# Attention in three pieces of space, g in 20 slots, two loads of w_out in mid-run

### What does this kernel compute?

```python
for c in range(768 // 32):                      # attention, 4 batches, 8 heads of 64
    keys = [8 memory keys, keys c*32-16 .. c*32+40]
    out[c] = softmax(q_c @ keys.T / 8) @ values
x = out.reshape(3072, 512)
h = x @ w_in                                    # 512 -> 2048
x = (h * sigmoid(h)) @ w_out                    # 2048 -> 512
logits = x @ phi                                # 32 slots, 4 for each of 8 experts
slot_input = softmax(logits, axis=0).T @ x      # over the tokens
slot_out[e] = relu(slot_input[e] @ w1[e]) @ w2[e]
out = softmax(logits, axis=1) @ slot_out
```

### Which lines change?

The scores of the attention have one buffer for all units but unit 1, which has one of its own in the space of a later place. The ring of v goes from 3 to 2. Attention then takes three half-weights of space instead of four. gB has 20 slots of 512 instead of 24, so that successive blocks share 12 slots, and from step 4 on a block's transposes wait for the dispatch of the block before. The updates of the running sums stand ahead of the transpose of step 4. Two loads of w_out are issued in mid-run, behind units 12 and 14, into places 13 and 12. The space of `acc` is place 22, free once the sums are folded; what was kept there in the tail (the transposed softmax, the slot outputs) goes to `w2c`, `part` and `logits`. In the first microseconds the order of loads differs.

```diff
@@ -18,7 +18,7 @@
 PAIRS = H // 2
 WIN = LEFT + CHUNK + RIGHT + NMEM
 QKW = PAIRS * QT + PAIRS * KEYS
-QK_RING, V_RING = 2, 3
+QK_RING, V_RING = 2, 2
 SB = 2
 NEG = -3.0e38
 HALF_W = 2048
...
@@ -112,32 +112,35 @@
         stats = at("stats", 4608, [128, 8])
         csoft = at("csoft", 4616, [128, 3, 4 * NG])
         foldd_sb = at("foldd", 4704, [128, SLOTS])
-        gT = at("gT", 4736, [128, GT_RING, TMAX])
-        R = 4736 + GT_RING * TMAX
+        row_stats = at("row_stats", 4736, [128, 3, SB, 2 * PAIRS])
+        gT = at("gT", 4800, [128, GT_RING, TMAX])
+        R = 4800 + GT_RING * TMAX
         negmax, blkmax, decay, esum, total = stats[:, 0:2], stats[:, 2:3], stats[:, 3:4], stats[:, 4:5], stats[:, 5:6]
         cmax, csum, crinv = (csoft[:, i, :] for i in range(3))
 
 
-        sc = at("sc", R, [128, SB, 2 * PAIRS, WIN])
-        pt = at("pt", R + 1024, [128, 4 * PAIRS, QT])
-        row_stats = at("row_stats", R + 2048, [128, 3, SB, 2 * PAIRS])
-        qk_sb = at("qk_sb", R + 2112, [128, QK_RING, 2, QKW])
-        v_sb = at("v_sb", R + 2112 + QK_RING * 2 * QKW, [128, V_RING, 2, H * D])
-        assert 2112 + QK_RING * 2 * QKW + V_RING * 2 * H * D <= 4 * HALF_W
+        sc_all = at("sc", R, [128, 2 * PAIRS, WIN])
+        pt = at("pt", R + 512, [128, 4 * PAIRS, QT])
+        qk_sb = at("qk_sb", R + 1536, [128, QK_RING, 2, QKW])
+        v_sb = at("v_sb", R + 1536 + QK_RING * 2 * QKW, [128, V_RING, 2, H * D])
+        assert 1536 + QK_RING * 2 * QKW + V_RING * 2 * H * D <= 3 * HALF_W
         rmax, rsum, rinv = (row_stats[:, i, :, :] for i in range(3))
 
-        x_odd = at("x_odd", R + 4 * HALF_W, [128, 2, KC, TMAX], fp32r)
-        x_even = at("x_even", R + 6 * HALF_W, [128, 2, KC, TMAX], fp32r)
-        x_short = at("x_short", R + 6 * HALF_W, [128, 2, KC, TOKS[0]], fp32r)
-
-        gB = at("gB", R + 8 * HALF_W, [128, 24, TMAX])
-        gB_short = at("gB_short", R + 8 * HALF_W, [128, NCH, TOKS[0]])
-        wot = at("wot", R + 8 * HALF_W + 8 * TMAX, [128, NF, HALF_W])
+        x_odd = at("x_odd", R + 3 * HALF_W, [128, 2, KC, TMAX], fp32r)
+        x_even = at("x_even", R + 5 * HALF_W, [128, 2, KC, TMAX], fp32r)
+        x_short = at("x_short", R + 5 * HALF_W, [128, 2, KC, TOKS[0]], fp32r)
+
+        gB = at("gB", R + 7 * HALF_W, [128, 20, TMAX])
+        gB_short = at("gB_short", R + 7 * HALF_W, [128, NCH, TOKS[0]])
+
+        wot = at("wot", R + 7 * HALF_W + 8 * TMAX, [128, NF, HALF_W])
+        sc_first = at("sc_first", R + 13 * HALF_W, [128, 2 * PAIRS, WIN])
 
         wh = at("wh", R + 14 * HALF_W, [128, NF, KC, 512], fp32r)
         wl = at("wl", R + 18 * HALF_W, [128, NF, KC, 512], fp32r)
         stage = at("w_stage", R + 18 * HALF_W, [128, NF, KC, 512])
         units = [at(f"unit{i}", R + i * HALF_W, [128, HALF_W]) for i in range(22)]
+        units.append(at("unit_acc", 1536, [128, HALF_W]))
         phi_sb = part[:, 0:KC * SLOTS].rearrange("p (k s) -> p k s", k=KC)
         gT_short = gT[:].rearrange("p s (a t) -> p (s a) t", a=2)
         acc_short = acc[:].rearrange("p i (a t) -> p (i a) t", a=2)
...
@@ -156,14 +159,14 @@
         def gb_of(b, k):
             if UNITS[b] == 2:
                 return gB_short[:, k, :]
-            return gB[:, k + 16 if b % 2 and k < 8 else k, :]
+            return gB[:, k + 16 if b % 2 and k < 4 else k, :]
 
         def gb_groups(b, i, j):
 
             rows, cols = slice(32 * i, 32 * i + 32), slice(32 * j, 32 * j + 32)
             if UNITS[b] == 2:
                 return gB_short[rows, :, cols]
-            return gB[rows, 8:24, cols] if b % 2 else gB[rows, 0:16, cols]
+            return gB[rows, 4:20, cols] if b % 2 else gB[rows, 0:16, cols]
 
         def bank(name):
             return ctx.enter_context(nc.psum_tensor(name, [128, 512], fp32))[:]
...
@@ -230,8 +233,11 @@
         def by_window(u):
             return s_of(u)[:, :, 0:4 * WIN].rearrange("p a (g k) -> p a g k", k=WIN)
 
+        def sc_u(u):
+            return sc_first if u == 1 else sc_all
+
         def sc_of(u):
-            return sc[:, u % SB, :, :].rearrange("p (a g) k -> p a g k", a=2)
+            return sc_u(u)[:].rearrange("p (a g) k -> p a g k", a=2)
 
         def heads(ap):
             return ap.rearrange("p (h k) -> p h k", h=4)
...
@@ -502,7 +508,7 @@
         def dve_gb(dve, b, k):
             c = NCH * b + k
             dve.wait_ge(g_done, c + 1)
-            if 0 < b < LAST and k >= 8:
+            if b and k >= (8 if b == LAST else 4):
                 dve.wait_ge(u_mm, b)
             elif b >= 2:
                 dve.wait_ge(u_mm, b - 1)
...
@@ -545,10 +551,10 @@
                 return
             dve.wait_ge(acc_done, 4 * b - 3 + i)
             if b % 2:
-                nc.vector.scalar_tensor_tensor(out=acc[:, i, 256:512], in0=acc[:, i, 256:512], scalar=decay[:],
-                                               in1=u_ps[i][:, 0:256], op0=ALU.mult, op1=ALU.add)
-                nc.vector.scalar_tensor_tensor(out=acc[:, i, 0:256], in0=acc[:, i, 0:256], scalar=decay[:],
-                                               in1=u_ps[i][:, 256:512], op0=ALU.mult, op1=ALU.add).then_inc(acc_done, 1)
+                nc.vector.scalar_tensor_tensor(out=acc[:, i, 128:512], in0=acc[:, i, 128:512], scalar=decay[:],
+                                               in1=u_ps[i][:, 0:384], op0=ALU.mult, op1=ALU.add)
+                nc.vector.scalar_tensor_tensor(out=acc[:, i, 0:128], in0=acc[:, i, 0:128], scalar=decay[:],
+                                               in1=u_ps[i][:, 384:512], op0=ALU.mult, op1=ALU.add).then_inc(acc_done, 1)
             else:
                 nc.vector.scalar_tensor_tensor(out=acc[:, i, :], in0=acc[:, i, :], scalar=decay[:],
                                                in1=u_ps[i], op0=ALU.mult, op1=ALU.add).then_inc(acc_done, 1)
...
@@ -591,22 +597,23 @@
                     dve_w2(dve)
                 if b == 0 and k == 14:
                     dve_w2_T(dve)
-                dve_gb(dve, b, k)
                 if 0 < b < LAST and k == dispatch_step(b):
                     for i in range(4):
                         dve_acc(dve, b - 1, i)
+                dve_gb(dve, b, k)
                 if b == LAST and 0 <= k - dispatch_step(b) < 4:
                     dve_acc(dve, b - 1, k - dispatch_step(b))
 
 
 
-        places = [(7, h_mm, NCH * LAST - NCH)] + [(i, o_mm, NUN) for i in range(4)]
-        places += [(4, h_mm, NCH * LAST), (5, h_mm, NCH * LAST)]
+        EARLY = 2
+        places = [(13, p_tr, 2), (12, w2t_mm, 1), (6, h_mm, NCH * (LAST - 1))] + [(i, o_mm, NUN) for i in range(3)]
+        places += [(3, h_mm, NCH * LAST), (4, h_mm, NCH * LAST)]
         for n in range(NF):
             places += [(14 + n, h_mm, NCH * LAST + 4 * (n + 1)), (18 + n, h_mm, NCH * LAST + 4 * (n + 1))]
             if n == 1:
-                places += [(i, u_mm, NB - 1) for i in (10, 11, 12, 13)]
-        places += [(6, h_mm, NCH * NB), (8, u_mm, NB), (9, u_mm, NB)]
+                places += [(i, u_mm, NB - 1) for i in (9, 10, 11)]
+        places += [(5, h_mm, NCH * NB), (7, u_mm, NB), (8, u_mm, NB), (22, uf_mm, 1)]
         own = len(places)
         places += [(places[u][0], si_mm, 1) for u in range(NF)]
         places += [(places[NF + u][0], ffn1_mm, 1 + u // 4) for u in range(NU - own - NF)]
...
@@ -625,10 +632,10 @@
         out_sets = [(h_ps[0], h_ps[1], o_ps, lp_ps), (lu_ps, ex_ps, s_ps, pt_ps)]
         hid, uT, si_part = gT_flat[:, 0:EF], gT_flat[:, 0:512], gT_flat[:, 512:1024]
         hT = gT_flat[:, EF:EF + E * EC * SLOTS].rearrange("p (e c s) -> p e c s", e=E, c=EC)
-        acc_flat = acc[:].rearrange("p i t -> p (i t)")
         last_u = gT_flat[:, EF:EF + 4 * 512].rearrange("p (i t) -> p i t", i=4)
         foldd = foldd_sb[:]
-        uf, cT, so_in = part, acc_flat[:, 512:512 + 4 * NG * SLOTS], acc_flat[:, 0:512]
+        uf, so_in = part, logits[:].rearrange("p g s -> p (g s)")[:, 0:512]
+        cT_parts = (w2c[:].rearrange("p q s -> p (q s)"), part[:, 256:512])
         siT, so4 = part[:, 0:KC * SLOTS], eB
 
         def transpose_hidden(pe, q):
...
@@ -714,28 +721,34 @@
             load_v(1)
             load_qk(2)
             load_w_in(1)
+            load_qk(3)
             load_v(2)
-            load_qk(3)
             load_w_in(2)
             load_v(3)
+            load_w_in(3)
             load_qk(4)
-            load_w_in(3)
             load_v(4)
-            load_qk(5)
             sp.dma_start(phi_sb, phi).then_inc(phi_in, 16)
             load_wot(0)
             load_wot(1)
+            load_qk(5)
             load_v(5)
             load_wot(2)
             load_wot(3)
             load_qk(6)
             load_v(6)
+            def load_unit(u):
+                where, s, count = places[u]
+                sp.wait_ge(s, count)
+                sp.dma_start(units[where][:], sources[u]).then_inc(unit_in[u], 16)
+
             for u in range(7, NUN):
                 load_qk(u)
                 load_v(u)
```

(24 more changed lines are left out.)

### What did one profiled run look like?

The page is one execution under the profiler, slowest core; times in us unless marked ns, Lnnn a source line. Parts: engine busy times, 40 slices in busy tenths (PEclk is TensorE's granted clock), DMA queues, the critical chain, the costliest instruction groups (busy, mean ns, idle before and its releaser), DMA issues.

```text
span 474.7 us, 12275 instructions
## 1 busy us (share of the span) xinstructions
PE 453.1 (95%) x5460; PEld 333.7 (70%) x5460; DVE 275.1 (58%) x531; ACT 138.7 (29%) x255; POOL 45.3 (10%) x43
## 2 busy tenths in 40 slices
PE   5899999999999999999999999999999999999972
PEld 5799667777776787767777677777677879634541
DVE  5657458665596566766666676558444556532123
ACT  2655233232331333323233323233111312201012
POOL 2475000000000000000000000000000000100000
PEclk9999999999999999999999999999999999999987
DMA  8989222220221122302221122020260489999996
GB/s 334 419 307 387 76 97 101 102 90 18 94 101 48 55 101 101 101 1 101 102 100 44 59 101 91 12 89 1 99 257 1 179 338 420 420 384 423 420 412 285
DMA packets 14308, 81.59 MB, mean 172 GB/s; under 512 B 1584, under 2 KB 1712, under 8 KB 7856
## 3 DMA queue, kind: packets, MB, share of 16 engines
q1 hardware_dynamic: 14256, 80.81, 43.8%
HBM read 74.51 MB, written 6.29 MB: 170 GB/s over the span
## 4 chain that ended last, share of the span: by engine, by line
PE 85%; DMA 6%; DVE 4%; ACT 1%; POOL 1%; issue 1%; DVEq 0%; SPq 0%; POOLq 0%
PE h_ps L294 54%; PE o_ps L276 6%; DMA unit<-w 5%; PE lpu_ps L310 5%; PE lpu_ps L330 4%; PE sx_ps L253 3%; PE pt_ps L262 2%; PE sx_ps L330 2%; PE h_ps L948 1%; PE sx_ps L885 1%; POOL sc L763 1%; PE lpu_ps L318 1%; PE h_ps L885 1%; DMA qk_sb<-qk 1%; PE o_ps L928 1%
## 5 line engine op out<-in xcount | busy, mean ns | idle before, releaser
L294 PE MATMUL h_ps<-x_odd,wh 128*128 128x512 f32 x384 | 126.8, 400 | 0.0
L499 DVE SCALAR_TENSOR_TENSOR gT<-gT,h_ps 128x512 f32<-128x512 f32 (+1 forms) x108 | 66.5, 616 | 98.1 <-ACT gT L398 97.6
L398 ACT ACTIVATE gT<-h_ps 128x512 f32<-128x512 f32 (+1 forms) x108 | 58.6, 543 | 185.5 <-PE h_ps L294 184.4
L294 PEld LDWEIGHTS h_ps<-x_odd,wh 128*128 128x128 f32 x384 | 72.1, 188 | 21.4 <-issue 5.1
L294 PE MATMUL h_ps<-x_even,wh 128*128 128x512 f32 x256 | 85.0, 400 | 0.0
L294 PE MATMUL h_ps<-x_odd,wl 128*128 128x512 f32 x192 | 74.9, 390 | 0.0
L509 DVE STREAM_TRANSPOSE gB<-gT 128x512 f32<-128x512 f32 x80 | 56.7, 709 | 1.9
L294 PEld LDWEIGHTS h_ps<-x_even,wh 128*128 128x128 f32 x256 | 48.0, 188 | 12.6 <-issue 2.2
L763 POOL TENSOR_TENSOR sc<-sc,row_stats 128x512 f32<-128x512 f32 x24 | 25.1, 1045 | 280.7 <-DVE row_stats L483 280.7
L294 PE MATMUL h_ps<-x_short,wh 128*128 128x256 f32 x256 | 50.6, 290 | 0.3 <-DVE x_short L488 0.3
L294 PE MATMUL h_ps<-x_even,wl 128*128 128x512 f32 x128 | 49.9, 390 | 0.0
(11 more groups left out here) (167 smaller groups left out, 494.4 us busy)
## 6 DMA issues: line engine op xcount, KB each, us to landing
unit<-w SPq DMA_DIRECT2D x32, 1024.0 KB, 10.6
qk_sb<-qk SPq DMA_DIRECT2D x24, 640.0 KB, 4.1
v_sb<-v SPq DMA_DIRECT2D x24, 512.0 KB, 5.5
out<-unit SPq DMA_DIRECT2D x6, 1024.0 KB, 7.7
w_stage<-w_in SPq DMA_DIRECT2D x4, 1024.0 KB, 11.0
wot<-w_outT SPq DMA_DIRECT2D x4, 1024.0 KB, 11.7
unit<-w_out SPq DMA_DIRECT2D x4, 1024.0 KB, 6.5
part<-phi SPq DMA_DIRECT2D x1, 64.0 KB, 3.9
```

Of the source, the lines that this page charges most:

```text
L294: last = nc.tensor.matmul(h_ps[k % 2][:, 0:TOKS[b]], w[:, n, kc, q * 128:(q + 1) * 128], x[:, lo, kc, 0:TOKS[b]], start=(kc == 0 and w is ...
L398: nc.scalar.activation(gt_of(b, k), h_ps[k % 2][:, 0:TOKS[b]], ACT.Tanh, scale=0.5).then_inc(tanh_done, 1)
L499: nc.vector.scalar_tensor_tensor(out=gt_of(b, k), in0=gt_of(b, k), scalar=1.0, in1=h_ps[k % 2][:, 0:TOKS[b]], op0=ALU.add, op1=ALU.mult).t ...
```

### How long did it take before?

| what | value |
|---|---|
| time, median of 3 runs | 475.18 us (475.09 to 475.52) |
| profiled execution, its own time | 476.51 us |
| its span in the profile | 474.7 us |
| TensorE busy | 453.1 us (95%) |
| VectorE busy | 275.1 us (58%) |
| ScalarE busy | 138.7 us (29%) |
| GpSimd busy | 45.3 us (10%) |
| bytes moved by DMA | 81.59 MB, mean 172 GB/s |

### What was predicted before the run?

The prediction took the DMA queue to bound the kernel's end; one load less behind the end of the slot inputs gave 475.2 - 2.5 = 472.7 us, range 471.9 to 474.0, other added work counted as off the path.

### What happened to the run time?

Run time stayed within half a per cent, down by 0.35%.

The changed kernel took 473.95 us (median of 11 runs; ten of them lie between 473.32 and 474.69), the kernel before 475.18 us (median of 11). The ratio is 0.9965, 95% interval 0.9952 to 0.9978: about 1.7 us less by the ratio, 1.2 us by the medians. One run of the changed kernel took 563.6 us at a mean granted clock of 0.754; the ratio leaves it out. In a second set of runs the changed kernel took 473.61 us, the kernel before 476.53 us, ratio 0.9944 (0.9925 to 0.9964). The profiled execution took 473.49 us, its span is 471.7 us against 474.7.

A forecast was written before the change was run, and what follows sets the result against it.

The forecast's parts named there:

- The limit: Kernel end: from 388 us the DMA queue is the limit, about 420 GB/s without a real gap, last load landing at 458.05.
- The worth of a load: Tail, 432 to 458 us: one load of 1.049 MB at 417 GB/s is worth 2.51 us.
- The gate opens at the same time: End of the slot inputs, 418.97 us: both kernels have 13 loads between 385 and 419, so no shift there.
- Therefore 2.5 us less: Behind the end of the slot inputs: 13 loads follow instead of 14, saving 2.5 us.
- The added work in mid-run is free: Before the tail: transposes 0.7 us later for VectorE, tighter v ring and mid-run loads lie off the path, costing nothing.
- The stores move along: Kernel end: the stores come behind the loads in the same queue and move with them.
- The way to the other side: Later transposes or tighter v ring stop TensorE 0.5 us in five blocks, gate 2.5 us later: 475.8 us; chance of slower 0.05.

### Why was the prediction right or wrong?

The main cause of the measured outcome: the space of the running sums is one more place, so one of the weight loads that could only start at the end of the slot inputs (418.9 us) is now issued ahead of it, and 13 loads follow instead of 14. With this place alone, on the kernel before, the time was 473.74 us, ratio 0.9964, against 473.95 us and 0.9965 for the whole change; with the rest of the change but without this place it was 476.58 us, ratio 1.002 (eight of these 12 runs had a mean granted clock of 0.991 or less; the other four took 474.85 to 475.27 us).

The prediction was 472.7 us, range 471.9 to 474.0; measured were 473.95 us, 0.05 us inside its upper end, with half of the forecast gain by the medians (1.2 us of 2.5) and two thirds by the ratio (1.7 us).

- The limit. The prediction read the tail as bound by the DMA queue, by 420 GB/s without a gap and 25.83 us "of nothing but transfers" to the last landing. The queue did set the end: with one load behind the gate left out of the changed kernel it took 471.54 us, 2.4 us less. But the 25.83 us were read wrongly. They run from the issue of the last load to its landing, and TensorE was busy for 23.2 of the 26 us from 432 to 458. It waited for weights behind the gate for only 2.9 us, of these 1.83 us for the last load, and for 1.7 us in the changed kernel. So 2.5 us was nearly all that the queue could give. From the changed kernel one load less behind the gate used up the rest: TensorE then waited for no weight behind the gate, and where the last load landed 2.7 us earlier, the last matmuls with weights ended only 2.0 us earlier.
- The worth of a load, 1.049 MB / 0.417 MB per us = 2.51 us. Right: between the first and the last load behind the gate the fastest DMA engine needed 2.48 to 2.50 us for each, in all eight traces.
- The gate opens at the same time. Right: 418.97 and 418.83 us.
- Therefore 2.5 us less. This is the term that was too large; it measured 1.4 us in the landing of the last load (458.06 to 456.64; 456.31 in a second execution). The prediction counted 13 loads in both kernels between 385 and 419 us and took equal counts for an equal state of the queue. It did not follow when each place comes free. The dispatch of block 5 (counted from 0), done at 390 us, frees one place less, so the transfers fall from 426 to 334 GB/s between 404 and 408 us and are behind when the gate opens. What was idle time at the gate before (371 and 363 GB/s) takes this up for the fastest of the 16 DMA engines, which lands the first load behind the gate 0.2 us later than before, but not for the slowest, which lands it at 426.2 instead of 424.7 us; and TensorE waits for the slowest. By the fastest engine the last load came 2.1 us earlier, by the slowest 1.4: of the 1.1 us that are missing from 2.5, 0.4 are in the fastest engine's time and 0.7 in the larger distance of the slowest, 3.0 us against 2.3. The prediction had no term for either, and that the loss stopped 0.05 us short of the end of its range is luck.
- The test of this. In the kernel before, a load behind the gate not made at all, and so not in the queue ahead of it either, brought the last landing from 458.06 to 455.24 us, 2.8 us, and the time to 473.00 us, 0.6 below the changed kernel in the same set of runs. But leaving out a load ahead of the gate in the changed kernel cleared the backlog (the first load behind the gate landed at 424.3 us) and bought at most 0.4 us, where 1.2 to 1.5 was expected. The gate opened 0.6 us later in that execution, and the engines, 0.4 us apart at that load, were 2.8 us apart again at the last. So the backlog accounts for the missing part of the gain in one pair of kernels and not in the other. That the slowest engine carries it is what the landings show; how much of its lag a cleared queue saves for good stays open (between 0 and 1.4 us by these two pairs), and so does whether the late gate belongs to that kernel or to one execution.
- The added work in mid-run is free. Right: 330.84 and 330.69 us at the 24th unit. The later transposes, the v ring of two and the two loads in mid-run cost nothing. They brought nothing either: the two loads gave places 12 and 13 an early use, but the queue is held by the gate and not by what stands ahead of it: with them and without the place of the sums, those four runs took as long as the kernel before mostly does (474.5 to 475.6 us).
- The stores move along. Right: the end follows the last landing by 15.1 us in both executions of the changed kernel.

The way to the other side that the prediction named, a stop of TensorE of half a microsecond in each of five blocks, did not occur: the two kernels are 0.15 us apart at the first unit and 0.15 us at the 24th.

### What carries over to other kernels?

When a queue runs through a gate (here the end of the slot inputs, which frees the next places), count what has to be moved behind the gate. A load taken from there gave 2.0 to 2.4 us; one taken from ahead of it gave at most 0.4 us, and two moved far ahead gave nothing. And follow the queue from place to place up to the gate: equal numbers of loads do not make an equal state, and the last landing is that of the slowest DMA engine, so a rate of 420 GB/s in the windows does not say when a wait ends.

Before pricing a shorter queue, add up how long the engine behind it really stands still. A DMA line of 25.83 us in the chain of waits held 1.83 us of idle time before the last matmuls with weights. All such waits together, 2.9 us here, bound what the queue can give beside a higher clock; in the changed kernel with one load less behind the gate they were gone.

### What did the runs show of the hardware that was not expected?

- The 16 DMA engines drift apart. At the first load behind the gate the first and the last landing event were 0.4 to 1.2 us apart in the four traces in which the transfers had just stopped there, 2.3 to 3.3 us in the four others; at the last load they were 2.0 to 3.3 us apart in all eight traces. A pause lets the slow engine catch up, and the gap then opens again. The events of the traces also have transfers of 16 KB for the instruction queue between the weights, seven from 385 us to the last landing in the kernel before, of 0.9 to 1.1 us each, where one 8 KB piece of a weight takes 0.3 us. The gap grows in steps, and the steps follow these transfers. In the eight traces it grew by more than 0.4 us from one load to the next 28 times between 383 us and the last landing; in 25 of them the load that widened it landed 1.9 to 4.1 us after the start of such a 16 KB transfer. In the changed kernel it went from 1.5 to 3.1 us at the load that landed at 410.3 us, behind one at 407.8. The three others are the last loads of three traces, 5.4 to 8.0 us after the last such transfer. So these transfers very probably hold single engines up; no run removed them.
- The kernel before has two groups of times. Of 45 runs in three sets 27 took up to 475.6 us and 18 took 476.1 to 477.8; but for the one of 563.6 us no run of the changed kernel (16) and none of the kernels with 13 or 12 loads behind the gate took over 474.7. Both profiled kernels with 14 loads behind the gate were of the upper kind (476.51 and 477.17 us), and both show a granted clock under 1.00 just around the last load (0.77 and 0.81; 0.91 and 0.66) and 16.6 to 16.7 us from the last landing to the end, where the traces without it have 15.1 to 15.8. TensorE had been busy for 2.95 and 2.17 of 4 us, and for 2.91 and 1.93 of 4, when it fell. The mean granted clock of the single runs, on record for 34 of the 45, goes the same way but not without exception: 0.992 to 0.996 in the 17 up to 475.6 us, 0.989 to 0.991 in 13 of the 17 above 476, and 0.993 or 0.994 in the other four. So an earlier last load seems to save another 1.5 us in some runs by keeping the clock. The ratios fit this, 0.9965 where one of 11 runs of the kernel before lay above 476 us and 0.9944 where nine of 11 did. What tips a run to one side, and what made the four slow at the clock of the faster ones, is open.
